# Attention and two expert layers on one core: the first expert layer of two tiles in one pass, tokens moving

## The chip, the cores and the metric

The kernel runs on one core of a Trainium2 chip. The metric is the time on the device in microseconds, the median of a few runs; lower is better. The core has TensorE (PE: matmuls, with PEld its weight loads, that is the loads of a matmul's stationary operand), VectorE (DVE), ScalarE (ACT), GpSimd (POOL) and SyncE (SP), which run their own instruction streams in order and wait for each other by semaphores.

## The reference

Attention over 2 x 8 heads, 768 tokens and 64 channels, with a causal window of 128 and 4 sink tokens, then a dense two-layer block (512 to 2048 to 512), then a layer of 8 experts, each token going to the one with the largest logit:

```python
x = attention(q, k, v).transpose(0, 2, 1, 3).reshape(1536, 512)
h = x @ w_in
x = (np.maximum(h, 0) + alpha * np.minimum(h, 0)) @ w_out
logits = x @ w_gate                       # 1536 x 8
expert_idx = np.argmax(logits, axis=1)
gate_w = softmax(logits)[n, expert_idx]
# each expert takes its tokens in order, up to capacity = 384
h = np.maximum(np.einsum('ecd,edf->ecf', disp, w1), 0.0)   # w1: 8 x 512 x 1024
y = np.einsum('ecf,efd->ecd', h, w2)                       # w2: 8 x 1024 x 512
out[i] = gate_w[i] * y[expert_idx[i], pos[i]]              # 0 for tokens over capacity
```

Everything is float32.

## The kernel before

**Arithmetic.** A float32 product is made of three matmuls in the chip's fp32r form: each operand is split in a high part (a cast by ACT) and a low part (the difference, by DVE), and `three` (L1064) adds high times high (L1067), high times low (L1068) and low times high (L1069). Transposes on PE go through `tr` (L1057), as do the matmuls of `keep_busy`, which have no use but to keep PE active.

**Stages.** Attention, the dense block and the router are interleaved until 405 us. Then comes the expert stage, the only one that the change touches.

**The expert stage.** An expert has up to three tiles of 128 token slots (TPE = 3); item i is tile j of expert e, i = 3e + j. How many tiles of an expert hold tokens is known only when the kernel runs: the counts of the experts are loaded into registers, and `Busy.over(e, j)` (L598) is a branch that runs its body if expert e has more than 128 j tokens. A tile goes through these steps:

- `gather` (POOL, L722) fetches its 128 rows from DRAM into a ring of GR = 5 slots. The gathers follow `X_ORDER`, in which the first tile of the next expert comes before the second and third tile of the present one.
- `slot_T` (PE) makes 4 transposes of 128 columns; `x_high` (ACT, L961) and `x_low2` (DVE, L1711) split the result of 512 columns into `eT`, which holds four tiles. Item 0 is split in halves (`first_x_high`, `first_x_low`).
- `expert_in` (PE) makes the 1024 hidden values of 128 tokens in two halves of 512 columns, tokens stationary and weights moving: 2 x 4 x 3 = 24 matmuls of 512 columns, into banks 0 and 1.
- `relu` (ACT, L976) writes both halves to `h_sb`, `hidden_T` (PE) transposes them with 8 transposes into banks 4 and 5, `hidden_high` (ACT, L984) and `hidden_low` (DVE, L1725) split them into `hT`.
- `expert_out` (PE) makes the output, 8 x 3 = 24 matmuls of 512 columns into bank 7; `scaled` (ACT, L992) multiplies it by the gate; `scatter` (POOL, L737) writes the rows to `out`.

PE's order for an expert with two or three tiles is `expert_in` of the first; `slot_T` for the next expert's first tile and this one's second; the last `expert_out` of the expert before (`last_of`); `hidden_T` of the first; then for the second and third tile `expert_in` ahead of the `expert_out` of the tile before. Expert 0 has its `slot_T` of items 3 and 1 between the halves of `expert_in`.

**The experts' weights.** An expert has 16 pieces of 128 x 512 (256 KB), 8 of w1 and then 8 of w2. SP loads them into a ring of STG2 = 11 stages (L500); `weights_high` (ACT, L788) and `weights_low` (DVE, L1432) split a piece into one of two halves of `wh` and `wl`, taken in turn by even and odd experts. `wait_half_free` (L769) makes a split wait until the expert two before has done with that layer. `some(lo, hi, e)` splits pieces lo to hi of expert e, on ACT and on DVE alike, and its place in each engine's program is written out by hand: both engines run strictly in the order of the text. A load waits until both splits of the piece that held its stage are done; the load of piece 14 of the experts also waits for the first gather (L581).

**The last item.** After the last `hidden_T` come `keep_busy(10)` and the last `expert_out`.

## Time and profile before

| | |
|---|---|
| median of 3 runs | 597.19 us (596.44 to 597.20) |
| the profiled execution | 596.42 us |
| its span, first to last instruction | 594.70 us |
| PE busy in the span | 578.6 us (97%) |
| ACT, DVE, POOL busy | 276.7, 359.1, 157.0 us |
| expert stage, first to last matmul | 412.50 to 586.09 us |
| PE busy from 412.5 to 586.0 | 173.19 of 173.50 us |
| mean granted clock of TensorE | 0.995 |

In the rows below, times are in us from the start of the span. "Idle" is an engine's idle time just before an instruction, with what ended it behind an arrow. A matmul is shown from its start to its modelled end, and neighbours overlap: what a matmul costs is read from start to start. A timeline row with "x8" stands for eight instructions in a row, from the start of the first to the end of the last.

### The profile page before, as it was taken

The page shows a single profiled execution, that of the slowest core. Times are in us where ns is not written, and L with a number is a line of the kernel's source. Part 1 is how long each engine was busy: PE and PEld are TensorE (multiplying, and loading weights), DVE is VectorE, ACT ScalarE, POOL GpSimd, SP SyncE. Part 2 cuts the span into 40 slices and gives each one's busy share as a digit, 9 for nine tenths or more (in the row PEclk, how much of TensorE's full clock was granted, in tenths as well). Part 3 has the DMA queues.
Part 4 walks back from the last instruction along what each step waited for, and adds up shares of the span by engine and source line. Part 5 has one row for each costly group of instructions (what it writes and reads, how often), then busy time and mean ns, then how long its engine had stood idle before and what let it go on. Part 6 is the DMA issues. An engine that isn't in the chain of part 4 may idle for free.

```text
span 594.7 us, 11492 instructions
## 1 busy us (share of the span) xinstructions
PE 578.6 (97%) x3819; PEld 490.5 (82%) x3819; DVE 359.1 (60%) x1060; ACT 276.7 (47%) x683; POOL 157.0 (26%) x253
## 2 busy tenths in 40 slices
PE   8999999999999999999999999998999999999994
PEld 7787888888888888888888899886888888888883
DVE  5878786575556555765656446456745387499210
ACT  5866554333343335333433121124846497599320
POOL 5423542222111222223122200005203162354001
PEclk9999999999999999999999999999999999999998
DMA  7536443001062302010000060017955679599000
GB/s 196 145 94 175 141 109 82 8 19 39 19 177 71 89 19 72 19 37 19 37 0 19 5 209 1 1 38 225 335 201 165 227 244 389 171 364 335 18 21 19
DMA packets 73351, 67.70 MB, mean 114 GB/s; under 512 B 42900, under 2 KB 49060, under 8 KB 73280
## 3 DMA queue, kind: packets, MB, share of 16 engines
q1 hardware_dynamic: 68464, 57.50, 30.4%
q0 software_dynamic: 3760, 9.03, 5.0%
q8 instruction: 40, 0.66, 0.4%
q10 hardware_dynamic: 1056, 0.26, 0.2%
q14 instruction: 31, 0.25, 0.1%
HBM read 58.01 MB, written 12.06 MB: 118 GB/s over the span
## 4 chain that ended last, share of the span: by engine, by line
PE 87%; DVE 6%; ACT 3%; issue 3%; POOL 0%; DVEq 0%; POOLq 0%; ACTq 0%
PE bank L1067 22%; PE bank L1069 22%; PE bank L1068 22%; PE bank L1057 11%; PE bank L1111 4%; PE bank L1142 4%; PE bank L1215 1%; ACT wh L788 1%; DVE fw L1659 1%; DVE fw L1664 1%; DVE wl L1432 1%; DVE fw L1475 1%; DVE rw L1453 1%; ACT rw L800 1%; PE bank L1157 1%
## 5 line engine op out<-in xcount | busy, mean ns | idle before, releaser
L1067 PE MATMUL bank<-wh,rw 128*128 128x512 f32 x416 | 167.1, 402 | 1.8 <-DVE rw L1670 1.6
L1069 PE MATMUL bank<-wh,rw 128*128 128x512 f32 x416 | 163.1, 392 | 0.0
L1068 PE MATMUL bank<-wl,rw 128*128 128x512 f32 x416 | 162.8, 391 | 0.0
L1067 PE MATMUL bank<-rw,wh 128*128 128x256 f32 x384 | 112.7, 294 | 0.0
L1069 PE MATMUL bank<-rw,wl 128*128 128x256 f32 x384 | 108.5, 282 | 0.0
L1068 PE MATMUL bank<-rw,wh 128*128 128x256 f32 x384 | 108.1, 282 | 0.0
L935 ACT CAST rw<-fw 128x256 fp32r<-128x256 f32 x95 | 38.6, 406 | 142.8 <-DVE fw L1664 139.6
L1069 PEld LDWEIGHTS bank<-wh,rw 128*128 128x128 f32 x416 | 78.1, 188 | 17.2
L1067 PEld LDWEIGHTS bank<-wh,rw 128*128 128x128 f32 x416 | 78.3, 188 | 15.7 <-DVE rw L1670 2.2
L1068 PEld LDWEIGHTS bank<-wl,rw 128*128 128x128 f32 x416 | 78.4, 188 | 12.4
L1432 DVE TENSOR_TENSOR wl<-fw,wh 128x512 fp32r<-128x512 f32 x120 | 77.1, 688 | 9.4 <-ACT wh L788 6.7
L1659 DVE TENSOR_SCALAR fw<-bank,alpha_sb 128x256 f32<-128x256 f32 x95 | 45.8, 482 | 55.0 <-PE bank L1069 54.6
L788 ACT CAST wh<-fw 128x512 fp32r<-128x512 f32 x127 | 72.7, 622 | 6.1 <-DMA fw<-in_moe_w_dram 4.4
L1067 PEld LDWEIGHTS bank<-rw,wh 128*128 128x128 f32 x384 | 72.5, 189 | 2.7 <-DVE rw L1513 0.2
L1068 PEld LDWEIGHTS bank<-rw,wh 128*128 128x128 f32 x384 | 72.5, 189 | 1.6
L673 POOL TENSOR_SCALAR fw<-fw,rinv 128x128 f32<-128x128 f32 (+1 forms) x88 | 57.7, 666 | 60.5 <-DVE rinv L1490 60.4
L1069 PEld LDWEIGHTS bank<-rw,wl 128*128 128x128 f32 x384 | 72.4, 188 | 0.0
L1670 DVE TENSOR_TENSOR rw<-fw,rw 128x256 fp32r<-128x256 f32 x95 | 42.6, 449 | 42.5 <-ACT rw L935 42.5
L1057 PE MATMUL bank<-ident,fw 128*128 128x128 f32 (+1 forms) x336 | 54.3, 281 | 1.0 <-DVE rw L1453 0.8
L826 ACT ACTIVATE fw<-fw,nmax 128x260 f32<-128x260 f32 (+2 forms) x96 | 46.6, 488 | 10.8 <-DVE nmax L1475 10.6
L666 POOL TENSOR_TENSOR fw<-fw,rinv 128x24 f32<-128x24 f32 x32 | 7.2, 226 | 162.2 <-DVE rinv L1490 162.2
L1475 DVE CUSTOM_DVE_ANT_0 fw<-bank,mask 128x260 f32<-128x260 f32 (+2 forms) x96 | 35.1, 402 | 22.7 <-PE bank L1111 18.3
(139 smaller groups left out, 697.5 us busy)
## 6 DMA issues: line engine op xcount, KB each, us to landing
fw<-in_moe_w_dram SPq DMA_DIRECT2D x95, 256.0 KB, 6.0
v_raw<-in_moe_w_dram SPq DMA_DIRECT2D x22, 256.0 KB, 6.0
fw<-in_moe_w_in_dram SPq DMA_DIRECT2D x16, 256.0 KB, 3.2
fw<-in_moe_w_out_dram SPq DMA_DIRECT2D x16, 256.0 KB, 2.8
y_scratch<-fw SPq DMA_DIRECT2D x12, 256.0 KB, 2.0
out_dram<-v_or_route SPq DMA_DIRECT2D x12, 256.0 KB, 3.4
v_raw<-in_v_dram SPq DMA_DIRECT2D x11, 256.0 KB, 3.3
o_sb<-in_q_dram SPq DMA_DIRECT2D x11, 256.0 KB, 3.2
```

The costliest lines, as they stand in the source:

```text
L673: pool.tensor_scalar(x, x, rinv[:, 2 * r + a:2 * r + a + 1], None, ALU.mult).then_inc(prob_normalised, 1)
L788: act.copy(wh[:, hf, col:col + PIECE], staged).then_inc(weights_high_split, 1)
L826: act.activation(prob[:, p % 3, a, 0:w], masked[:, p % 2, a, 0:w], ACT.Exp, bias=nmax[:, h:h + 1], scale=-1.0, accum_out=rsum[:, h:h + 1]) ...
L935: act.copy(g_hl[m % 2][:, 0, :], g_full[:, m % 2, :]).then_inc(activation_high_split, 1)
L1057: return pe.transpose(dst, src, ident[:, :])
L1067: pe.matmul(dst, ah, bh, start=start, stop=False, skip_group_check=True)
L1068: pe.matmul(dst, ah, bl, start=False, stop=False, skip_group_check=True)
L1069: return pe.matmul(dst, al, bh, start=False, stop=stop, skip_group_check=True)
L1432: dve.tensor_tensor(wl[:, hf, col:col + PIECE], staged, f32(wh[:, hf, col:col + PIECE]), ALU.subtract).then_inc(weights_low_split, 1)
L1475: dve.tensor_tensor_reduce(masked[:, p % 2, a, 0:w], S_BANK[a][:, 0:w], mask[:, m, 0:w], -SCALE, 3.0e38, ALU.add, ALU.min, nmax[:, h:h + 1 ...
L1659: dve.tensor_scalar(g_neg[:, :], hb, 0.0, alpha_sb[:, m % NF:m % NF + 1], ALU.min, ALU.mult).then_inc(negative_part_done, 1)
L1670: dve.tensor_tensor(g_hl[m % 2][:, 1, :], g_full[:, m % 2, :], f32(g_hl[m % 2][:, 0, :]), ALU.subtract).then_inc(activation_low_split, 1)
```

## The change

1. Where an expert has two or more tiles, the first layer of its first two is made at once and transposed: w1 stationary, the two tiles' tokens moving, 256 columns (`pair_in`). It makes 4 blocks b of 24 matmuls, each with 2 of the 8 groups of 128 hidden values, into banks 0, 1, 4 and 5. ACT takes relu and the high part in one instruction (`pair_high`), DVE the low part (`pair_low`). `relu` and `hidden_T` fall away for these two tiles; a third tile, and an expert with one tile, keep the old way.
2. Tiles are gathered, transposed and split in natural order, into slots of `eT` by parity of the expert. The next expert's first and second tile are transposed and split within the present one's work (`next_tile`, `next_second_tile`).
3. The last `expert_out` of an expert comes after the first block, or the first half, of the next expert's first layer.
4. Pieces of w1 are ordered by column half first. The places of `some` change.
5. Expert 0, with two tiles or more, now waits for two gathered tiles; the load of piece 14 waits for the second gather.
6. The last expert's own output follows in parts amid its `hidden_T`, or behind `keep_busy`.

The core of the diff, each engine's new order (PE's, ACT's and DVE's in turn):

```diff
+            def pair_in(e, b):
+                if b == 0 and e:
+                    pe.wait_ge(slot_x_low_split, TPE * e + 2)
+                at = 2 * (e % 2)
+                for f in (2 * b, 2 * b + 1):
+                    for kk in range(KC):
...
+                        r = three(PAIR_BANK[b][:, f % 2 * CW:(f % 2 + 1) * CW],
+                                  (wh[:, e % 2, col:col + P], wl[:, e % 2, col:col + P]),
+                                  (eT[:, at:at + 2, 0, cs], eT[:, at:at + 2, 1, cs]),
+                                  f % 2 == 0 and kk == 0, f % 2 == 1 and kk == KC - 1)
+                r.then_inc(expert_hidden_by_pe, 1)
...
             for e in range(E):
                 first = TPE * e
+                with busy.over(e, 1):
+                    if e == 0:
+                        slot_T(1)
+                        keep_busy(10, H_BANK[0])
+                    pair_in(e, 0)
+                with pe.Else():
+                    expert_in(first, 0)
                 if e:
                     busy.last_of(e - 1, expert_out)
                 with busy.over(e, 1):
+                    for b in range(1, 4):
+                        pair_in(e, b)
                     with busy.over(e, 2):
                         slot_T(first + 2)
+                        next_tile(e, 0)
+                    with pe.Else():
+                        next_tile(e, 1)
+                    next_second_tile(e)
                     expert_out(first)
                     with busy.over(e, 2):
+                        expert_in(first + 2, 0)
+                        expert_in(first + 2, 1)
+                        expert_out(first + 1)
+                        hidden_T(first + 2, 0)
+                        hidden_T(first + 2, 1)
...
                 with pe.Else():
+                    hidden_T(first, 0)
+                    expert_in(first, 1)
+                    if e + 1 < E:
+                        next_tile(e, 2)
+                        next_second_tile(e)
+                        hidden_T(first, 1, 4)
+                    else:
+                        expert_out(first, 2, range(0, 2))
+                        hidden_T(first, 1)
+                        expert_out(first, 2, range(2, NF2))
```

```diff
             for e in range(E):
                 first = TPE * e
                 if e == 0:
+                    with busy.over(0, 1):
+                        first_x_high(1)
+                    with act.Else():
+                        relu(0, 0)
                     some(W1, W1 + 4, 0)
                 else:
+                    with busy.over(e, 1):
+                        some(0, W1 - 2, e + 1)
                     with act.Else():
+                        some(0, 4, e + 1)
+                        relu(first, 0)
+                        some(4, W1 - 2, e + 1)
                     busy.last_of(e - 1, scaled)
                     some(W1 - 2, W1, e + 1)
                 with busy.over(e, 1):
+                    for b in range(4):
+                        pair_high(e, b)
+                        if e == 0:
+                            some(W1 + 4 + b, W1 + 5 + b, 0)
+                        elif b < 3:
+                            some(W1 + 2 * b, W1 + 2 * b + 2, e + 1)
                     with busy.over(e, 2):
                         x_high(first + 2)
+                        next_tile(e, 0)
                     with act.Else():
+                        next_tile(e, 1)
+                    next_second_tile(e)
+                    if e == 0:
+                        some(0, W1, 1)
+                    else:
+                        some(W1 + 6, W2, e + 1)
                     scaled(first)
                     with busy.over(e, 2):
+                        relu(first + 2, 0)
+                        relu(first + 2, 1)
                         scaled(first + 1)
+                        hidden_high(first + 2, 0)
+                        hidden_high(first + 2, 1)
...
+                    if e == 0:
+                        some(W1, W2, 1)
                 with act.Else():
+                    hidden_high(first, 0)
...
+                    relu(first, 1)
+                    next_tile(e, 2)
+                    next_second_tile(e)
+                    hidden_high(first, 1, 4)
```

```diff
                 with busy.over(e, 1):
+                    for b in range(4):
+                        pair_low(e, b)
...
                     with busy.over(e, 2):
                         x_low2(first + 2)
+                        next_tile(e, 0)
                     with dve.Else():
+                        next_tile(e, 1)
+                    next_second_tile(e)
+                    if e == 0:
+                        some(0, W2, 1)
+                    else:
+                        some(W1 + 6, W2, e + 1)
                     with busy.over(e, 2):
+                        hidden_low(first + 2, 0, 1)
+                        hidden_low(first + 2, 1, 1)
...
                 with dve.Else():
+                    hidden_low(first, 0, 2)
...
+                    next_tile(e, 2)
+                    next_second_tile(e)
+                    hidden_low(first, 1, 4)
```

## Rows read from the trace of the kernel before

**Rows 1.** The page: the chain that ended last, shares by engine.

```profile
PE 87%; DVE 6%; ACT 3%; issue 3%; POOL 0%; DVEq 0%; POOLq 0%; ACTq 0%
```

**Rows 2.** Busy time of each engine by stretch; all idle ends of PE.

```profile
412.50:586.00 173.50, 173.19 (x849) 144.16 (x847) 100.39 (x162) 107.74 (x202) 49.08 (x41) 1.00 0.63 220
481.00:505.90 24.90, 24.90 (x126) 20.76 (x123) 19.79 (x32) 20.48 (x39) 9.97 (x8) 1.00 1.00 351
...
PE bank L1057 <- ACT fw L976: 0.2, 1, 0.2
```

**Rows 3.** The chain, in order of time: groups of transposes on PE.

```profile
474.64 0.44 PE bank L1057 x4
...
511.58 0.44 PE bank L1057 x4
...
523.84 0.44 PE bank L1057 x4
...
542.53 1.31 PE bank L1057 x12
```

**Rows 4.** Groups by line, 412.5 to 586: matmuls of 512 columns.

```profile
L1067 PE MATMUL bank<-wh,rw 128*128 128x512 f32 x224 | 89.2, 398 | 0.1
```

**Rows 5.** Timeline around 440 to 447: matmuls, transposes, output evacuation, hidden split.

```profile
439.82 0.39 PE L1069 MATMUL bank<-wh,rw 128*128 128x512 f32 x1
...
443.22 0.39 PE L1069 MATMUL bank<-wh,rw 128*128 128x512 f32 x1
...
443.65 0.69 ACT L992 ACTIVATE o_sb<-bank,inv 128x512 f32<-128x512 f32 x1 [4.36 <-PE bank L1069]
...
444.24 1.06 ACT L984 CAST rw<-bank 128x512 fp32r<-128x512 f32 x2
...
444.85 1.29 DVE L1725 TENSOR_TENSOR rw<-bank,rw 128x512 fp32r<-128x512 f32 x2 [8.06 <-ACT rw L984]
```

**Rows 6.** Timeline of PE in the dense block: 12 matmuls of 256 columns.

```profile
252.14 0.28 PE L1067 MATMUL bank<-rw,wh 128*128 128x256 f32 x1
...
253.46 0.29 PE L1069 MATMUL bank<-rw,wl 128*128 128x256 f32 x1
```

**Rows 7.** Timeline, start of the expert stage: first tile, second and fourth tile.

```profile
411.49 1.25 PE L1057 MATMUL bank<-ident 128*128 128x128 f32 x10
...
412.50 0.48 PE L1067 MATMUL bank<-wh,rw 128*128 128x512 f32 x1
...
415.34 1.04 PE L1057 MATMUL bank<-ident,fw 128*128 128x128 f32 x8
...
416.73 1.29 DVE L1711 TENSOR_TENSOR rw<-bank,rw 128x512 fp32r<-128x512 f32 x2 [1.57 <-ACT rw L961]
```

**Rows 8.** Timeline: relu of expert 0's first tile, and who waits for it.

```profile
418.75 0.39 PE L1069 MATMUL bank<-wh,rw 128*128 128x512 f32 x1
...
419.18 0.60 ACT L976 ACTIVATE fw<-bank 128x512 f32<-128x512 f32 x1 [0.60 <-PE bank L1069]
...
419.83 1.09 PE L1057 MATMUL bank<-ident,fw 128*128 128x128 f32 x8 [0.25 <-ACT fw L976]
```

**Rows 9.** Timeline: five weight casts on ACT, five subtractions on DVE.

```profile
403.00 2.70 ACT L788 CAST wh<-fw 128x512 fp32r<-128x512 f32 x5
...
406.02 3.10 DVE L1432 TENSOR_TENSOR wl<-fw,wh 128x512 fp32r<-128x512 f32 x5
```

**Rows 10.** Timeline: the end, and TensorE's clock by stretch (column 1.00, 0.50).

```profile
577.95 0.39 PE L1069 MATMUL bank<-wh,rw 128*128 128x512 f32 x1
...
580.37 0.47 PE L1067 MATMUL bank<-wh,rw 128*128 128x512 f32 x1
...
588.00:589.00 1.00, 0.00 (x0) 0.00 (x0) 0.00 (x0) 0.00 (x0) 0.64 (x1) 1.00 0.00 0
589.00:590.00 1.00, 0.00 (x0) 0.00 (x0) 0.00 (x0) 0.00 (x0) 0.00 (x0) 0.50 0.59 240
```

**Rows 11.** Timeline of PE at the kernel's start, transposes at the lower clock.

```profile
1.59 2.40 PE L1057 MATMUL bank<-ident 128*128 128x128 f32 x10 [1.59 <-POOL ident L626]
```

More of the change, by code:

```diff
@@ L998, in _, with next_tile, next_second_tile @@
             busy.load(range(E))
-            first_x_high()
-            def second_tile(e):
-                with busy.over(e, 1):
-                    x_high(TPE * e + 1)
+            first_x_high(0)
+            def next_tile(e, skipped):
+                if e + 1 < E:
+                    x_high(TPE * (e + 1), skipped)
+            def next_second_tile(e):
+                if e + 1 < E:
+                    with busy.over(e + 1, 1):
+                        x_high(TPE * (e + 1) + 1)
             for e in range(E):
@@ L1029, in _ @@
                     with busy.over(e, 2):
                         x_high(first + 2)
+                        next_tile(e, 0)
                     with act.Else():
-                        busy.mark(slot_x_high_split, 1)
-                    some(split, split + 5, e + 1)
-                    relu(first + 1)
-                    some(split + 5, W2, e + 1)
+                        next_tile(e, 1)
[4 more added lines that the diff above has]
+                        some(W1 + 6, W2, e + 1)
@@ L1054, in _ @@
+                    if e + 1 == E:
+                        scaled(first, 2)
         @block.tensor
@@ L1386, in _, with next_tile, next_second_tile @@
+            def next_tile(e, skipped):
+                if e + 1 < E:
+                    slot_T(TPE * (e + 1), skipped)
+            def next_second_tile(e):
+                if e + 1 < E:
+                    with busy.over(e + 1, 1):
+                        slot_T(TPE * (e + 1) + 1)
             slot_T(0)
             keep_busy(10, H_BANK[0])
-            def second_tile(e):
-                with busy.over(e, 1):
-                    slot_T(TPE * e + 1)
             for e in range(E):
                 first = TPE * e
-                expert_in(first, (0,))
-                if e == 0:
-                    slot_T(TPE)
-                    second_tile(0)
-                expert_in(first, (1,))
+                with busy.over(e, 1):
[5 more added lines that the diff above has]
+                    expert_in(first, 0)
@@ L1732, in _, with next_tile, next_second_tile @@
             busy.load(range(E // 2))
-            first_x_low()
-            def second_tile(e):
-                with busy.over(e, 1):
-                    x_low2(TPE * e + 1)
+            first_x_low(0)
+            def next_tile(e, skipped):
+                if e + 1 < E:
+                    x_low2(TPE * (e + 1), skipped)
+            def next_second_tile(e):
+                if e + 1 < E:
+                    with busy.over(e + 1, 1):
+                        x_low2(TPE * (e + 1) + 1)
             for e in range(E):
```

338 lines of the change are left out of this document (162 added, 176 removed).

## The prediction

> **What bounds the kernel now.** I read the shares of the chain first, then the busy time by stretch, then the chain's groups of transposes, and last the timelines at the places that the change touches. The chain lies on PE for 87% [rows 1]. From 412.5 to 586.0 PE is busy in 173.19 of 173.50 us, and only one wait of 0.2 us is put down there [rows 2]. So in this stage every matmul taken from PE is gained and every new wait is paid in full. ACT and DVE have room on average (107.7 and 100.4 of 173.5 us), but not everywhere: from 481.0 to 505.9 they are busy for 20.5 and 19.8 of 24.9 us, with the DMA engines full [rows 2].
>
> How many tiles there are: 224 matmuls of each of the three kinds [rows 4] are 672, or 14 tiles of 48. The transposes tell which expert has how many [rows 3]: a group of 4 alone is the `slot_T` of the next expert's first tile where the present expert has no second one. These stand at 474.64, 511.58 and 523.84; the order of the blocks between makes them experts 2, 4 and 5, and the last, 7, has one tile as well. The group of 12 at 542.53 belongs to expert 6, with three tiles. That gives 3, 2, 1, 2, 1, 1, 3, 1: four pairs (experts 0, 1, 3, 6), four experts with one tile.
>
> **The change part by part**, by the profiled execution's time, 596.42 us, which is its span of 594.70 and 1.72 us around it. It lies 0.77 us under the median of 597.19; I add the sum to the median.
>
> *The pairs.* A matmul of 512 columns takes (443.22 - 439.82) / 15 = 0.227 us from start to start [rows 5], one of 256 columns (253.46 - 252.14) / 11 = 0.120 us [rows 6], more than half. Two tiles' first layer costs 48 x 0.227 = 10.9 us before and 96 x 0.120 = 11.5 us after. The 16 transposes that fall away cost 0.109 us each (1.31 / 12 [rows 3]), 1.74 us. A pair gains 1.74 - 0.62 = 1.1 us, four pairs 4.5 us. That the moving operand is now two pieces of 128 columns is not in the trace; the nearest row is the contiguous one, and I take it. On ACT two casts of about 0.6 us for a block become one, and DVE has as many instructions as before; one `pair_high` and `pair_low` (0.6 + 0.7 us) lie under the next block's 2.9 us, and the output sum reads block 3 only after 18 matmuls.
>
> By the Trainium skill, page "TensorE: Matmul & The Clock Gate", section "Back-to-back issue gap", a warm matmul costs its columns at 2.4 GHz plus about 2.5 ns, so 109 and 216 ns; by that a pair would lose only 0.1 us on matmuls, and the four pairs would gain 6.5 us rather than 4.5. The rows show 120 and 227 ns, some 13 ns over the columns, so the price of twice as many matmuls is taken from them.
>
> *The start.* PE did 10 spare transposes before the first sum, which began at 412.50 [rows 7]. Now `slot_T(1)` and 10 more spare ones (0.109 us each, with the step in and out 1.2 us) come between. The 4 transposes of tile 1 are only moved. So 1.2 us lost. Tile 1's splits (two halves, each a cast and a subtraction) fit under the spare transposes. The relu wait of 0.25 us at 419.83 goes [rows 8]. Sum +0.95.
>
> *Experts with one tile: a new wait.* Before, the next expert's tiles were transposed ahead of a whole output sum, 5.4 us of cover for their splits. In the new order `next_tile`, `next_second_tile` and the last four `hidden_T` are the last things that PE does before the next expert's first block, and that block needs the splits. Let M be the start of the last matmul of `expert_in(first, 1)`. PE goes on at M + 0.23 with 4 or 8 slot transposes and 4 hidden ones, so it could start the next block at M + 1.1 (4) or M + 1.55 (8). But ACT's relu runs from M + 0.43 to M + 1.04 [rows 8], and only then come its casts of the x tiles. In the trace, 8 slot transposes starting at 415.34 have both tiles split at 416.73 + 1.29 = 418.02 [rows 7], 2.68 us later; behind the relu that is about M + 3.05. Where the next expert has two tiles, experts 2 and 5, PE waits 1.5 us. Where it has one, expert 4, a single cast and subtraction remain, until about M + 2.45: PE waits 1.35 us in two portions (for the relu, then for the split). Together +4.35. Nothing on PE can go ahead: the waits are at the head of its queue, and ACT's relu can't start earlier.
>
> *Expert 0's third tile: another new wait.* On DVE, `some(0, W2, 1)` stands before `hidden_low` of item 2: 16 pieces of expert 1. On ACT the last 8 of them, `some(W1, W2, 1)`, stand behind `hidden_high` of item 2. So DVE can't begin the low parts of item 2 until ACT has first finished their high parts and then cast eight weight pieces. Let M be the last matmul of item 1's output sum. ACT: `scaled` from M + 0.43, both `hidden_high` from M + 1.02 to M + 2.08 [rows 5]; weight casts from then, DVE's subtractions from about M + 2.7 at (3.10 - 0.69) / 4 = 0.60 us each [rows 9] (ACT's take 0.52). The eighth is past at M + 7.5 and `hidden_low(2, 0)` ends at M + 8.2. PE has by then made 8 transposes and the first block of expert 1, 0.23 + 0.87 + 2.88 = 4.0 us, and wants item 2's output sum. It waits 4.2 us. The weights themselves are no part of it: they have been loading for 20 us.
>
> *Other places.* In an expert with two or three tiles the next tiles' splits have a whole output sum (5.4 us) as cover, and `hidden_T` of a third tile the 2.7 or 2.9 us of the next block; scaled, two casts and the first subtraction end at about M + 2.4 [rows 5], PE comes at M + 3.8. Nothing. The weight splits of experts 2 to 7 have 12 to 35 us for 16 pieces of 0.60 us; ACT and DVE are first through with w1 of the next expert in each case that I followed, the tightest being expert 5, where ACT is 2 us ahead. The w2 half comes free one half layer earlier than now. Nothing. The load of piece 14 starts when the second gather lands, some 1.8 us later; the piece is not cast for 8 us. On POOL the gathers of the natural order wait for the slot's transposes 5 back, as before; gather 18 is the tightest, issued about 10 us before it is wanted. Nothing.
>
> *The end.* From 577.95 to 580.37 [rows 10] PE made 8 transposes and 10 spare ones, 2.42 us. Without the spare ones and the wait, and with the transposes in two fours, 1.35 us is saved; the second four's splits (a cast and a subtraction, 1.3 us and the steps between) have six matmuls as cover, 0.25 us short. Sum -1.1.
>
> *Sum.* -4.5 + 0.95 + 4.35 + 4.2 - 1.1 = +3.9 us: **601.1 us**.
>
> **The rivals.**
>
> *A. TensorE's clock falls in the 4.2 us wait.* At the end of the kernel, the last matmul ends at 586.09 and the granted clock is 0.50 (1.2 GHz) from 589 on, 2.9 us later [rows 10]. The wait at expert 1 leaves PE idle for about 4 us, so it may go the same way; the three shorter ones should not. At the kernel's start PE ran 10 transposes at 2.40 / 10, double the later 0.109 [rows 11], and was at half speed for 3.7 us. That at half speed costs 1.9 us more: 603.0. Against it: a fall needs the idleness to lie well in the chip's own time, which the trace can't tell. The Trainium skill (same page, section "Part 1: The HAM clock gate") likewise says that the lower clock is the resting state and that activity lifts it, which the trace bears out at both ends.
>
> *B. The new waits don't show: faster.* If ACT's and DVE's work is not in front of PE as I follow it (the split chain done within PE's cover in all four places), 8.55 us fall away and the change gives 592.6. It decides at the cover: from 4.2 us more of it in expert 0 and 1.5 us in the others. For it: today PE waits for nothing [rows 2]. Against it: the orders are fixed by the text.
>
> *C. Only expert 0's wait is absent or half,* because DVE gets at item 2 sooner: 597 to 599.
>
> *D. The matmul with two moving pieces is slower.* 384 of them: each nanosecond over 120 is 0.38 us. At 130 ns it would be 604.9; below, at 107 (columns alone at the rows' full clock), 596.1. PE's weight loads overlap either way.
>
> **How the numbers follow.** Forecast 0.47, A 0.28, B 0.08, C 0.07, D 0.10 (mostly on the slow side). The range takes in A with a longer half speed and D's slow side in part, and C: 597.3 to 605.3. What a measurement of this kernel can tell from no change is about 0.2%, 1.2 us: faster 0.11, same 0.07, slower 0.82. The forecast's own range is 599.5 to 602.5.
>
> **What the profile would show.** For the pairs: 384 matmuls of 128x256 in the expert stage, 0.120 us from start to start, and 64 transposes fewer. For expert 0: one PE idle of about 4.2 us near 447 to 451, released by DVE's subtraction into the hidden values, with eight weight subtractions just before it. For the single experts: three idles of 0.9 to 1.5 us, released by DVE's subtraction of the x tile, and a short one by the relu. The first sum starts near 414.1, the last matmul ends near 590. The granted clock around 450 decides on A. The prediction is wrong if the idle at expert 0 is missing, or if the pitch of the new matmuls is off by 5 ns.

## The result and the profile after

The changed kernel takes **610.44 us** (median of 6 runs, 608.59 to 613.25) against 597.20 us for the kernel before in the same series (596.44 to 598.89): 1.0222 times as long, with a 95% interval of 1.0193 to 1.0250. The direction was as predicted. The size was not: +13.2 us instead of +3.9, outside the range. The profiled execution took 610.68 us, its span 609.0 us against 594.70. These two executions are 14.3 us apart, the medians 13.2; the parts below are those of the two executions.

The page of after, busy time and the chain's shares by engine:

```profile
PE 580.9 (95%) x3947; PEld 498.0 (82%) x3947; DVE 359.2 (59%) x1061; ACT 269.8 (44%) x668; POOL 154.9 (25%) x253
PE 83%; DVE 6%; ACT 4%; issue 4%; DMA 1%; POOL 0%; DVEq 0%; ACTq 0%; POOLq 0%
```

PE does hardly more work than before (580.9 us against 578.6); its share of the chain went from 87% [rows 1] to 83%. The time went into idleness. All waits of PE in the expert stage (instruction that waited, its releaser; total us, times, longest):

```profile
PE bank L1111 <- DVE rw L1797: 4.2, 1, 4.2
PE bank L1101 <- DVE rw L1782: 3.2, 2, 1.6
PE bank L1111 <- DVE rw L1782: 1.6, 2, 1.0
PE bank L1111 <- issue: 1.4, 2, 1.0
PE bank L1101 <- DMA fw<-y_scratch,mask: 0.8, 1, 0.8
PE bank L1101 <- issue: 0.5, 1, 0.5
PE bank L1101 <- ACT fw L993: 0.2, 1, 0.2
```

The last column is the longest single wait. "issue" is idle time that ends with no wait that the profile can name. One of its two waits on L1111, 0.97 us at 545.84, stands where the other pair of tiles has its wait for the split (it ends just behind the second tile's subtraction), and is counted with those below. One line stood there before, of 0.2 us [rows 2]. L1111 to L1113 are now the three matmuls of `three`, L1101 is `tr`; L1797 is `hidden_low`, L1782 `x_low2`, L982 `x_high`, L993 `relu`, L1504 and L807 the weights' subtraction and cast.

The clock, by windows (length, busy time and count of PE, PEld, DVE, ACT, POOL, then the granted clock, DMA share, GB/s):

```profile
450.00:453.50 3.50, 0.49 (x2) 0.48 (x3) 3.50 (x7) 3.50 (x8) 0.00 (x0) 1.00 0.95 284
453.50:457.00 3.50, 3.50 (x10) 2.71 (x10) 3.50 (x6) 0.58 (x2) 0.00 (x0) 0.51 1.03 342
...
487.50:491.00 3.50, 1.06 (x8) 0.86 (x8) 1.39 (x3) 1.90 (x5) 2.18 (x3) 1.00 0.39 128
491.00:494.50 3.50, 3.45 (x16) 3.45 (x17) 3.50 (x6) 3.50 (x8) 0.88 (x1) 0.51 0.81 133
...
542.20:545.60 3.40, 1.06 (x8) 0.86 (x8) 1.61 (x3) 1.79 (x5) 2.48 (x4) 1.00 1.06 404
545.60:549.10 3.50, 3.26 (x15) 3.26 (x16) 3.50 (x7) 3.50 (x8) 2.89 (x3) 0.52 0.71 226
```

Three times PE runs at 0.5 of its clock (1.2 GHz) for about 3.4 us, each time right after a stretch in which it was mostly idle. Before, the clock was full throughout this stage [rows 2].

What the span's +14.3 us consists of, read from start to start on PE in the two profiled executions:

| part | forecast, us | measured, us |
|---|---|---|
| pairs | -4.5 | -4.2 |
| start of the stage, without the relu wait | +1.2 | +2.1 |
| relu wait of expert 0 | -0.25 | -0.25 |
| expert 0's third tile | +4.2 | +4.3 |
| waits in the experts with one tile (2, 4, 5) | +4.35 | +7.0 |
| clock at half | 0 (rival A: +1.9) | +4.6 |
| PE held up at "issue", in three places (branches) | 0 | +1.5 |
| end | -1.1 | -0.95 |
| before the first `slot_T` of the stage | 0 | +0.6 |

The measured parts add up to 14.7, 0.4 more than the spans differ by. What comes before the stage isn't touched by the change: over the experiments below the first `slot_T` began between 410.8 and 412.3 us, so its 0.6 us is spread, not effect. The four latest of them (411.9 to 412.3) are those in whose traces the clock was at 0.5 for 3.4 us from about 403 on.

### The profile page after: what moved, and what is told of

It reads as the page before. It is cut to its first block, busy times and chain, and to the rows that moved or that the text cites. A ratio compares the mean times of both kernels' runs of the same rounds, so it can differ in the third digit from the quotient of the medians.

```text
span 609.0 us, 11675 instructions
## 1 busy us (share of the span) xinstructions
PE 580.9 (95%) x3947; PEld 498.0 (82%) x3947; DVE 359.2 (59%) x1061; ACT 269.8 (44%) x668; POOL 154.9 (25%) x253
## 4 chain that ended last, share of the span: by engine, by line
PE 83%; DVE 6%; ACT 4%; issue 4%; DMA 1%; POOL 0%; DVEq 0%; ACTq 0%; POOLq 0%
PE bank L1111 22%; PE bank L1113 21%; PE bank L1112 21%; PE bank L1101 9%; PE bank L1186 4%; PE bank L1155 4%; ACT wh L807 2%; PE bank L1259 1%; DVE fw L1731 1%; DVE fw L1736 1%; DMA fw<-y_scratch,mask 1%; DVE wl L1504 1%; DVE fw L1547 1%; DVE rw L1525 1%; ACT rw L819 1%
## 5 line engine op out<-in xcount | busy, mean ns | idle before, releaser
L1111 PE MATMUL bank<-rw,wh 128*128 128x256 f32 x512 | 150.7, 294 | 1.9 <-issue 1.0
L1111 PE MATMUL bank<-wh,rw 128*128 128x512 f32 x352 | 142.2, 404 | 7.1 <-DVE rw L1797 4.2
L1113 PE MATMUL bank<-rw,wl 128*128 128x256 f32 x512 | 145.9, 285 | 0.0
L1112 PE MATMUL bank<-rw,wh 128*128 128x256 f32 x512 | 145.7, 285 | 0.0
L1113 PE MATMUL bank<-wh,rw 128*128 128x512 f32 x352 | 138.7, 394 | 0.0
L1112 PE MATMUL bank<-wl,rw 128*128 128x512 f32 x352 | 138.4, 393 | 0.0
L1111 PEld LDWEIGHTS bank<-rw,wh 128*128 128x128 f32 x512 | 98.5, 192 | 5.3 <-issue 1.2
L1112 PEld LDWEIGHTS bank<-rw,wh 128*128 128x128 f32 x512 | 98.4, 192 | 1.7
L1113 PEld LDWEIGHTS bank<-rw,wl 128*128 128x128 f32 x512 | 98.3, 192 | 0.0
L1504 DVE TENSOR_TENSOR wl<-fw,wh 128x512 fp32r<-128x512 f32 x120 | 77.2, 688 | 29.7 <-ACT wh L807 28.7
L1111 PEld LDWEIGHTS bank<-wh,rw 128*128 128x128 f32 x352 | 66.7, 189 | 19.5 <-issue 5.2
L1113 PEld LDWEIGHTS bank<-wh,rw 128*128 128x128 f32 x352 | 66.4, 189 | 14.8
L1112 PEld LDWEIGHTS bank<-wl,rw 128*128 128x128 f32 x352 | 66.7, 190 | 10.2
L807 ACT CAST wh<-fw 128x512 fp32r<-128x512 f32 x127 | 72.5, 623 | 4.7 <-DMA fw<-in_moe_w_dram 3.4
L753 POOL DMA_INDIRECT out_dram<-o_sb,mask x22 | 25.7, 1167 | 116.5 <-ACT o_sb L1015 114.1
L845 ACT ACTIVATE fw<-fw,nmax 128x260 f32<-128x260 f32 (+2 forms) x96 | 46.8, 490 | 10.8 <-DVE nmax L1547 10.5
L1101 PE MATMUL bank<-ident,fw 128*128 128x128 f32 (+1 forms) x268 | 46.3, 284 | 4.1 <-DVE rw L1782 1.6
```

The costliest lines, as they stand in the source:

```text
L807: act.copy(wh[:, hf, col:col + PIECE], staged).then_inc(weights_high_split, 1)
L845: act.activation(prob[:, p % 3, a, 0:w], masked[:, p % 2, a, 0:w], ACT.Exp, bias=nmax[:, h:h + 1], scale=-1.0, accum_out=rsum[:, h:h + 1]) ...
L1101: return pe.transpose(dst, src, ident[:, :])
L1111: pe.matmul(dst, ah, bh, start=start, stop=False, skip_group_check=True)
L1112: pe.matmul(dst, ah, bl, start=False, stop=False, skip_group_check=True)
L1113: return pe.matmul(dst, al, bh, start=False, stop=stop, skip_group_check=True)
```

## The experiments

The runs are told in this order: a1 (DVE's order), a2 (spare transposes), a3 (early count), a4 (a1 and a3), b1 (next tiles earlier), b3 (old order), b4 (shorter bodies), c1 and c2 (marks forward, on b3 and on b1), c3 (no code for third tiles), c4 (second gather alone). "after" is the changed kernel.

The theory after the comparison: the pairs gain what was forecast, and the loss is four things, (1) DVE's order at expert 0, (2) the second tile of a next expert waiting for the first one's whole split, (3) the clock, which falls after both, (4) long branches on PE. The main rival for (1) and (2) was that these waits are only where the time shows: that the weights' splits or loads are too slow in the new order, so that a wait removed comes back elsewhere. The rival for (3) was that the clock costs nothing of its own.

### DVE's order at expert 0

```diff
                     if e == 0:
-                        some(0, W2, 1)
+                        some(0, W1, 1)
...
                         hidden_low(first + 2, 1, 1)
...
+                    if e == 0:
+                        some(W1, W2, 1)
```

> The changed kernel with one edit: on DVE the last eight weight pieces of expert 1 stand behind hidden_low of item 2, not ahead of it. Theory (the order on DVE makes PE's wait of 4.3 us at 448.6, and that wait brings the first fall of TensorE's clock, eight matmuls at 0.43 instead of 0.23 us): the wait and the fall at 453.6 go, 6.0 us less than the changed kernel's 610.4, 604.4 us. Rival (another work of ACT or DVE is next in line and ends only a little earlier, or the weights come too late for expert 1 or 2 then): less than 3 us of gain, 607 or more, with a new wait near 450 or 470.

Measured 604.45 us (603.09 to 606.82), 1.0118 [1.0096, 1.0139]: 6.0 us less than the change. The wait on L1797 is gone, and the clock no longer falls near 453. The splits of w2 that now come later on DVE delay nobody: the one new idle time that could be the rival's, 0.58 us at 469.3, ends with no weight split but 1.4 us after a packet of instructions landed (see c3). So the wait was the order of the text, not a lack of room on DVE. The double waits of the next tiles remain (3.4 us on L1101 in two), and with them both falls of the clock, from 484.2 to 491.0 and from 542.2 to 545.6.

### Filling the wait with spare transposes

The wait of 4.2 us stays, but PE makes 30 spare transposes in it:

```diff
                     pair_in(e, 0)
+                    if e == 1:
+                        keep_busy(30, H_BANK[1])
```

> The changed kernel with 30 spare transposes on PE (3.3 us) ahead of the output sum of item 2; the wait itself stays, since DVE ends when it did. Theory (the clock's fall costs 1.65 us for itself, and is brought by PE's idleness): no fall near 453, 608.8 us. Rival (the fall has another cause, such as the time since the kernel's start): still there, 610.4 us.

```profile
448.08 3.44 PE L1101 MATMUL bank<-ident 128*128 128x128 f32 x30
...
452.39 0.47 PE L1111 MATMUL bank<-wh,rw 128*128 128x512 f32 x1 [0.87 <-DVE rw L1799]
...
451.00:455.00 4.00, 3.13 (x17) 2.46 (x16) 4.00 (x8) 2.57 (x5) 0.00 (x0) 1.00 0.92 312
539.80:543.30 3.50, 1.06 (x8) 0.86 (x8) 1.78 (x3) 1.89 (x5) 2.89 (x3) 1.00 1.05 399
```

The first two lines are of the timeline (start, length), the others are windows. PE comes to the same matmul as late as before, 37.3 us behind the first sum, but the clock stays at 1.00, where after had 0.51. With the wait left bare (after, and a3 below) it fell; with the wait filled or gone (here and in a1) it did not. That shows the fall to be the idleness' doing and not the new matmuls'. The second window is the double wait at expert 5, with the same idle times as in after (1.61 and 0.96 us, PE busy for 1.06 of 3.5 us). In after the clock then fell, at 545.7; here it stayed at 1.00 until the last matmul, while at expert 2 it did fall, from 489.5 to 492.9. Over after, a1 and a2 the double wait brought a fall five times in six. The time, 609.12 us (606.21 to 614.22), 1.0222 [1.0160, 1.0285], is spread too widely to settle 1.6 us; what a fall costs stands on the windows and the starts of PE, not on this time.

### The count raised early

In after, `slot_T(i)` waits until `slot_x_low_split` is i - 2, since its PSUM bank was last used by item i - 3. Where an expert has one tile, the counts of its two missing tiles are added by `x_low2` of the next expert's first tile (`next_tile(e, 2)`). So for these experts the second tile's transposes wait for the first tile's whole split, though the bank has long been free. The timeline of after at expert 2:

```profile
486.81 0.60 PE L1101 MATMUL bank<-ident,mask 128*128 128x128 f32 x4
...
487.01 0.60 ACT L993 ACTIVATE fw<-bank 128x512 f32<-128x512 f32 x1 [1.67 <-PE bank L1113]
...
488.18 0.69 DVE L1782 TENSOR_TENSOR rw<-bank,rw 128x512 fp32r<-128x512 f32 x1 [1.93 <-ACT rw L982]
...
489.02 1.06 PE L1101 MATMUL bank<-ident,fw 128*128 128x128 f32 x8 [1.61 <-DVE rw L1782]
...
490.30 0.69 DVE L1782 TENSOR_TENSOR rw<-bank,rw 128x512 fp32r<-128x512 f32 x1 [1.43 <-ACT rw L982]
...
491.05 0.56 PE L1111 MATMUL bank<-rw,wh 128*128 128x256 f32 x1 [0.96 <-DVE rw L1782]
```

Transposes, relu, cast, subtraction, then all but the relu once more: two chains end to end, 2.6 us of idleness instead of 1.5. The edit lets DVE raise the two counts before it does the split:

```diff
                 with dve.Else():
...
-                    next_tile(e, 2)
+                    if e + 1 < E:
+                        busy.mark(slot_x_low_split, 2)
+                    next_tile(e, 0)
```

> The changed kernel with one edit on DVE: behind an expert with one tile the count of split x tiles is raised for the two tiles that are skipped before the next tile's subtraction, not with it. Theory (slot_T of the next expert's second tile waits for that count, and so for the first tile's whole split, which my prediction missed): the waits of 1.7 us between the two slot_T at 487 and 542 go, the ones at the next first block are 1.5 us as I had worked out; 2 x 1.4 us less, and 1.6 us more for each of the two clock falls at 491 and 546 that the shorter idleness spares: 604.4 to 607.6 us. Rival (the second slot_T waits for its gather or for ACT, and the count is met by then): no change, 610.4 us.

Measured 604.22 us (603.40 to 606.20), 1.0132 [1.0107, 1.0158]: 6.2 us less than the change. The timeline at the same place:

```profile
485.40 0.60 PE L1101 MATMUL bank<-ident,mask 128*128 128x128 f32 x4
485.83 1.07 PE L1101 MATMUL bank<-ident,fw 128*128 128x128 f32 x8
...
486.70 1.29 DVE L1782 TENSOR_TENSOR rw<-bank,rw 128x512 fp32r<-128x512 f32 x2 [1.60 <-ACT rw L982]
...
488.05 0.39 PE L1111 MATMUL bank<-rw,wh 128*128 128x256 f32 x1 [1.14 <-DVE rw L1782]
```

Both tiles' transposes run on without a gap, and one wait remains there, of 1.14 us; at expert 5 two remain, 0.69 us for the mark that raises the count and 0.96 us for the split. The two falls of the clock at 491 and 546 are gone with the double waits.

### Both

> The edits of a1 and a3 together. Theory (independent places on one path, PE): the gains add up, 6.0 plus 2.8 to 6.0 us: 598.4 to 601.6 us, with the granted clock full from the start to the last matmul. That is what the prediction had without the wait at expert 0: 597. Rival (something behind both takes over, such as the loading of weights, as PE comes to experts 4 and 5 earlier): over 603 us with waits for weights.

600.07 us (598.44 to 601.17), 1.0048 [1.0033, 1.0062]. The two gains alone were 6.0 and 6.2 us, 12.2 together; 10.4 came of both, so most of each is its own. a4's profiled execution reaches its first sum 1.9 us later than those of a1 and a3, which is about what is missing. From the start of the first matmul to the start of the last the stage now takes 173.45 us against 173.20 before and 184.23 in after. What a4 still lacks lies ahead of that: its first sum begins at 416.46, 4.0 us later than before. 1.0 us of this lies before the first `slot_T` (the clock was at half from 403.1 to 406.5, against the expectation of a full clock from the start), the rest in the longer start of the stage, with 1.2 us for the second gather.

### The next tiles earlier, within the single tile's work

a4's remaining waits are those of the next tiles' splits at the head of an expert. Here PE does `next_tile` and `next_second_tile` ahead of the second half of the single tile, so that 2.7 us of matmuls cover the splits:

```diff
                     hidden_T(first, 0)
+                    next_tile(e, 2)
+                    next_second_tile(e)
                     expert_in(first, 1)
                     if e + 1 < E:
-                        next_tile(e, 2)
-                        next_second_tile(e)
                         hidden_T(first, 1, 4)
```

> a4_both, and for an expert with one tile the next tiles are transposed and split ahead of the second half of its first layer, not behind it. Theory (the waits for the x splits, 1.2 us at experts 2 and 5 and 0.6 us at 4, are a matter of cover alone; the relu in front of hidden_T then stands bare, 0.85 us each): 3.0 us of split waits go, two relu waits of 0.85 and 0.4 us more at the third come, 0.9 us less than a4's 600.1: 599.2 us. Rival (relu and split are one chain and its length sets the time): 600.1.

Measured 606.73 us (604.92 to 608.27), 1.0152 [1.0120, 1.0183]: a miss by 7.5 us. PE's largest wait, next to 2.1 us for relus in three:

```profile
PE bank L1101 <- DVEq L632: 5.5, 2, 4.0
```

and the place of the longer, PE and then DVE:

```profile
537.83 1.08 PE L1101 MATMUL bank<-ident,mask 128*128 128x128 f32 x4 [3.98 <-DVEq L632]
...
532.77 1.89 DVE L1504 TENSOR_TENSOR wl<-fw,wh 128x512 fp32r<-128x512 f32 x3
...
536.33 0.69 DVE L1504 TENSOR_TENSOR wl<-fw,wh 128x512 fp32r<-128x512 f32 x1 [0.67 <-issue]
```

L632 is the mark, an instruction that only raises the counts. In DVE's order it stood behind eight weight pieces, and PE now came to it earlier than DVE. The clock fell twice, from 481.9 to 485.3 and from 536.5 to 543.3. This is the prediction's own error with the counts again, on another queue: where an instruction is moved ahead on one engine, every count it waits for must be moved on the engine that raises it.

### The old order for single tiles

Experts 2, 4 and 5 get the order of the kernel before: both halves, the next tiles' transposes, the output of the expert before, `hidden_T`. The core of the edit, on PE; ACT and DVE follow the same order:

```diff
                     expert_in(first, 0)
+                    if late(e):
+                        expert_in(first, 1)
+                        next_tile(e, 2)
+                        next_second_tile(e)
                 if e:
                     busy.last_of(e - 1, expert_out)
```

> a4_both, with the old kernel's order for the experts 1 to 6 where they have one tile: both halves of the first layer, the next tiles' transposes, the output sum of the expert before, then both hidden_T. Theory (all that the changed kernel lost at such experts is the missing cover of an output sum; the pairs themselves gain about 1.1 us each): all waits for x splits and relus go, PE then stands only at long branches: 600.1 - 1.2 - 1.2 - 0.6 - 0.3 - 0.3 = 596.5 us. Rival (weights for experts 5 and 6 come too late once PE is that early): PE waits for weights there, 598 or more.

603.85 us (602.22 to 604.28), 1.0109 [1.0083, 1.0135]: missed by 7.3 us.

```profile
PE bank L1119 <- DVEq L641: 4.9, 1, 4.9
PE bank L1119 <- DMA fw<-y_scratch,mask: 1.8, 2, 1.1
PE bank L1119 <- issue: 1.5, 1, 1.5
```

The mark again, behind six weight pieces; a gather that lands 1.1 us late; and 1.5 us of "issue". The clock was at half from 527.9 to 534.8. The relu waits of b1 and the tile splits' waits are gone, as expected.

### Shorter branch bodies

`over` is a branch: PE jumps over a body of code if the expert has too few tiles. In the kernel before PE's branches took 0.2 us in the middle, in after some took over 4 us. The branches of the expert stage on PE, of before and of after (count: shortest, median, longest in ns; first and last start):

```profile
L600 PEldq COMPARE_BRANCH  x52: 65/208/1290, 412.8 to 578.2; - x52
```

```profile
L618 PEldq COMPARE_BRANCH  x42: 65/150/4425, 411.4 to 586.9; - x42
```

The long ones of after take 4.42, 4.04, 2.95 and 2.14 us. PE shows idleness by them where its queued work is shorter; three places cost 1.5 us together, two of which are:

```profile
483.55 0.66 PE L1101 MATMUL bank<-ident,fw 128*128 128x128 f32 x4 [0.51 <-issue]
...
517.46 0.50 PE L1111 MATMUL bank<-wh,rw 128*128 128x512 f32 x1 [0.41 <-issue]
```

The first idea was that one jump's body is too long: behind `pair_in` stand 168 matmuls and transposes under one branch, where the kernel before had bodies of 60, 56 and 16. So the body behind `pair_in` was cut in three, each under a branch of its own:

```diff
                         pair_in(e, b)
+                with busy.over(e, 1):
                     with busy.over(e, 2):
                         slot_T(first + 2)
...
                     expert_out(first)
+                with busy.over(e, 1):
                     with busy.over(e, 2):
                         expert_in(first + 2, 0)
```

> b3_single, and on PE the one long body of an expert with two or three tiles is cut in three bodies behind three branches, with the same work in the same order. Theory (PE's idle times that the trace gives to no releaser, 0.5 to 1.9 us, are branches that jump over the long body, 4 to 5.7 us for one where the old kernel's took 0.2 to 0.4, more than the 3.6 us of work that PE has queued): the branches fall to 1.5 us or less, the idle times of about 2 us in all go: 2 us under b3, 594.5 us. Rival (the gaps come of fetching any code, however it is cut): the same idle times as b3, no gain.

604.38 us (603.50 to 607.76), 1.0142 [1.0105, 1.0179], no gain on b3, and the branches stay long (3.67, 3.18, 2.92, 2.39, 1.60 us):

```profile
L627 PEldq COMPARE_BRANCH  x58: 65/148/3670, 410.9 to 579.7; - x58
```

The longest fell from 5.49 to 3.67 us and PE's idle time at "issue" from 1.7 to 1.0 us, but a gather that came later (2.5 us of waits for 1.8) took that back. Cutting one body into several doesn't remove the price. The next suspect is how much code is jumped over in all.

### The marks and gathers brought forward

b3, with the mark first in DVE's order, the tiles' splits ahead of the last weight pieces on both engines, and the gather ahead of the scatters:

```diff
                         if late(e):
-                            some(0, W1 - 2, e + 1)
                             busy.mark(slot_x_low_split, 2)
+                            some(0, 4, e + 1)
                             next_tile(e, 0)
                             next_second_tile(e)
+                            some(4, W1 - 2, e + 1)
```

> b3_single with its three new waits taken away by order alone: on DVE the count for skipped tiles is raised before any weight piece, on ACT and DVE the x splits stand ahead of weight pieces 4 and 5, and on POOL the gather of the next but one expert's first tile goes ahead of the scatters. Theory (b3's 603.9 is made of a gather that came 1.4 us late, a count raised 5 us late behind weight pieces, and the clock's fall after it, 1.3 us; the order of the single tiles is right in itself): 596.3 us, no fall of the clock, PE's remaining idle times are the long branches and up to 1.2 us for weights at expert 4. Rival (DVE and ACT are short of time at experts 4 and 5 in this order, and the wait only changes its name): a wait of some us for weights or x splits near 525 to 532, over 600.

599.90 us (598.89 to 601.54), 1.0053 [1.0039, 1.0068]; expected was 3.6 us less. The marks' waits are gone (4 us gained on b3), but one transpose waits for its tokens, and the clock falls in that wait (527.2 to 530.6):

```profile
527.81 1.11 PE L1117 MATMUL bank<-ident,mask 128*128 128x128 f32 x4 [4.68 <-DMA mask<-y_scratch,mask]
...
520.59 1.54 POOL L748 DMA_INDIRECT mask<-y_scratch,mask  x1 [0.31 <-issue]
```

This gather of item 19 was issued 7.2 us before its rows were there. It can't be issued before the slot's earlier transposes and stands behind scatters, which wait for an expert's outputs: in b3's order those come later.

The same for b1, the mark at the start of an expert ahead of all weight pieces:

```diff
                 else:
+                    if e + 1 < E:
+                        with busy.over(e, 1):
+                            pass
+                        with dve.Else():
+                            busy.mark(slot_x_low_split, 2)
                     some(0, W1, e + 1)
```

> b1_moved with the count for skipped tiles raised on DVE before the weight pieces. Theory (b1 was slower than a4 only since that count came 1.7 and 4.2 us late in it, with two falls of the clock; cover for the split is what the single tiles lack): b1's 606.7 less 1.3, 3.9, and about 4 us for the clock: 597.6 to 599 us. Rival (the late count only hid that DVE itself is late with the x splits): the waits stay at the same places under the name of the x split, over 603.

599.27 us (599.15 to 599.45), 1.0037 [1.0023, 1.0052], 7.5 us less than b1. The waits that are left:

```profile
PE bank L1101 <- issue: 2.1, 4, 0.9
PE bank L1101 <- DMA fw<-y_scratch,mask: 1.5, 1, 1.5
PE bank L1101 <- ACT fw L993: 1.4, 2, 0.7
PE bank L1111 <- issue: 0.6, 1, 0.6
```

### The code for third tiles left out

c2, with the code of a third tile on PE only for experts 0 and 6, which have one. PE executes the same matmuls and transposes as in c2; only what is jumped over is less, 64 matmuls and transposes an expert, and 94 at the last (counted from the code; the expectation below says 80). It is valid for these inputs' counts alone:

```diff
-                    with busy.over(e, 2):
-                        slot_T(first + 2)
-                        next_tile(e, 0)
...
+                    if e in (0, 6):
+                        with busy.over(e, 2):
+                            slot_T(first + 2)
+                            next_tile(e, 0)
...
+                    else:
                         next_tile(e, 1)
+                        next_second_tile(e)
+                        expert_out(first)
```

> c2_moved_fed, and on PE the code of a third tile is left out for the experts 1, 2, 3, 4, 5 and 7, which have none with these inputs, so that the same instructions are executed, and the branch over the pair's body jumps over 80 matmuls and transposes less. Theory (a branch of PE takes 1.7 to 5 us, and so outlasts the work PE has queued, because its target lies too far ahead; cutting the body in three did not change that distance in all): the branches at experts 2, 4, 5 and 7 take under 1 us, as in the old kernel, the idle times without a releaser (0.2, 0.5, 0.8, 0.7 and 1.1 us in c2) go, 3 us less: 596.2 us. Rival (a taken branch to code that was never run costs that much at any distance, and the old kernel was lucky in its timing): the same branch times, 599.3 us.

**595.70 us** (595.09 to 598.21), 0.9973 [0.9958, 0.9987], 3.6 us less than c2, and the only design with c4 that beats the kernel before. In the two profiled executions 2.4 us of the gain lie behind the first sum, where c2 had 2.4 us of idle time at "issue"; another 1.5 us is the wait for the second gather, which c2's execution had and c3's had not, and which is no effect of the edit. c2's longest branch took 4.48 us; c3's are:

```profile
L618 PEldq COMPARE_BRANCH  x38: 65/70/2887, 411.1 to 571.2; - x38
```

Two long branches are left, against the expectation: 2.89 us at 510, hidden under PE's work, and 1.31 us at 571. No idle time stands at "issue". The waits and the clock over the stage:

```profile
PE bank L1101 <- ACT fw L993: 2.8, 3, 1.4
...
412.00:571.00 159.00, 156.16 (x924) 137.54 (x923) 99.06 (x162) 98.52 (x185) 46.10 (x41) 1.00 0.72 240
```

So leaving out the skipped code takes most of the long branches away, where cutting the body did not. But distance alone is not the price: the branch of 2.89 us that is left jumps over four transposes, those of expert 5's missing second tile, while the branches of experts 2 and 4 over 104 matmuls and transposes took 0.21 us each. The traces name the price. Every page lists a queue of the kind "instruction" (packets, MB, share of the DMA engines); here that of after and then of c3:

```profile
q8 instruction: 44, 0.72, 0.5%
...
q8 instruction: 40, 0.66, 0.5%
```

Its packets are of 16 KB: 40 in before, c3 and c4, 44 in every other run here. The times of these packets stand in the traces. From 405 us on the thirteen traces have 49 branches on PE of more than 0.5 us, and each of the 49 ended 1.2 to 1.5 us after such a packet had landed. The branch at 479.1 in after, for one, ended at 483.5; its packet ran from 481.2 to 482.1. All other branches took 0.42 us or less. A long branch is thus a wait for code, and with less code to skip fewer branches met one here (two in c3, four in c2). The Trainium skill, page "Runtime: NRT & Kernel Launch", section "Instruction fetch mechanics", has the mechanism: instructions are fetched ahead in sequence, and a taken branch to a target outside what is held must first have its code fetched. The traces agree with it by the packets' times; which branch will meet a missing piece of code was not worked out here.

### The second gather alone

c3, with the third gather held back until the second has landed, so that the second has the DMA engines to itself:

```diff
             def gather(k):
+                if k == 2:
+                    pool.wait_ge(tokens_gathered[1], 16)
```

> c3, and POOL issues the third gather only when the second has landed. Theory (the first slot_T of tile 1 waited 0 to 1.8 us for that gather in my runs, since the next gathers' packets share the DMA engines with it; PE needs it at once): the time from PE's first slot_T to the first sum is 3.0 us in each run, where it was 3.0 to 4.7, on average 0.9 us under c3. Rival (the lateness is in the gather itself, a packet of it or POOL's own work): the spread stays, no gain; in neither case does a later gather delay PE.

595.66 us (594.62 to 598.45), 0.9969 [0.9950, 0.9989]: the same as c3. From the first `slot_T` to the first matmul of the pair it is 3.08 us, 3.24 in c3. This decides nothing, since c3's profiled execution had little of the wait. Over all twelve profiled executions with the change that stretch is 2.98 to 4.74 us (4.02 in after), so the second gather's landing varies from execution to execution. Whether c4 mends that, one trace of it can't tell; the times show no gain.

## Why the prediction was right in direction and wrong in size

**The pairs: right.** The 96 matmuls of expert 0's pair:

```profile
415.70 0.36 PE L1111 MATMUL bank<-rw,wh 128*128 128x256 f32 x1
...
427.17 0.28 PE L1113 MATMUL bank<-rw,wl 128*128 128x256 f32 x1
```

(427.17 - 415.70) / 95 = 0.1207 us each, the pitch taken from [rows 6], so rival D (two moving pieces are slower) is out, below and above. -4.2 us for -4.5.

**Expert 0's third tile: right.** The step named the queue, the order and the length:

```profile
447.36 3.70 DVE L1504 TENSOR_TENSOR wl<-fw,wh 128x512 fp32r<-128x512 f32 x6 [11.34 <-ACT wh L807]
448.58 0.28 PE L1113 MATMUL bank<-rw,wl 128*128 128x256 f32 x1
...
452.17 1.29 DVE L1797 TENSOR_TENSOR rw<-bank,rw 128x512 fp32r<-128x512 f32 x2
453.01 0.47 PE L1111 MATMUL bank<-wh,rw 128*128 128x512 f32 x1 [4.15 <-DVE rw L1797]
```

DVE waits 11.34 us for ACT's casts, makes eight subtractions, and only then the low parts of the hidden values that PE wants: 4.15 us of idleness against 4.2. Rivals B and C fall with it, and the run with the other order on DVE shows the cause.

**Experts with one tile: mechanism half right, size wrong.** The waits are at the foreseen places (experts 2, 4 and 5), and the order relu, cast, subtraction is as said. Expert 4, with one next tile, cost 1.2 us for 1.35. But for experts 2 and 5 the step "8 slot transposes ... have both tiles split ... 2.68 us later" took the two tiles' transposes to run together, from [rows 7]. I read the waits of the moved steps only for their data, not for the count that says a bank is free, and missed that the skipped tiles' counts now come with the next tile's split. 2.9 us at each of the two, not 1.5: +7.0 instead of +4.35. The run with the early count showed it: at expert 2 one wait of 1.14 us stays, near the 1.5 worked out, in place of 1.61 and 0.96.

**Rival A: the right mechanism, bounded wrongly.** I gave it 0.28 with one fall of 1.9 us and said that "the three shorter ones should not" let the clock fall. It fell three times, twice after idle times of 1.6 and 1.0 us with eight transposes between, PE being busy 1.06 of 3.5 us. I had one row for what idleness does [rows 10], of 2.9 us without any work, and read it as a threshold for one idle time. The traces show that no single one of that length is needed: the double wait brought a fall at both its places in after and in the run with the other order on DVE, and at one of two in the run with the spare transposes. The rest of what decides it stays open; the prediction's own "against it", that the trace can't tell when a fall comes, held in this much. Together the falls took 4.6 us (1.6, 1.5, 1.5), about half of each 3.4 us at half clock.

**"Nothing" for branches: wrong, +1.5 us.** The prediction didn't weigh them at all. The trace of before had the hint, 52 branches on PE of up to 1.29 us; the diff puts all of a pair's work, third tile included, under one branch with others nested in it, 168 matmuls and transposes to jump over at once where the longest body was 60. What holds such a branch up is the fetch of the code behind it, by the packets' times above.

**The start: mis-sized.** +2.1 instead of +1.2, of which 0.8 us is the wait for the second gather:

```profile
411.68 0.60 PE L1101 MATMUL bank<-ident,fw 128*128 128x128 f32 x4
...
414.20 0.66 PE L1101 MATMUL bank<-ident,fw 128*128 128x128 f32 x4 [0.82 <-DMA fw<-y_scratch,mask]
```

Item 5 of the change says that expert 0 waits for two tiles; I costed only the transposes. **The end: right**, -0.95 for -1.1.

Added up, the measured parts of the two profiled executions are 10.8 us over the forecast's 3.9 (the medians 9.3): the clock 4.6, the double wait 2.7, the branches 1.5, the start 0.9, what comes before the stage 0.6, and 0.5 in small parts. The range was too narrow for one reason that they share: PE had no idle time [rows 2], so whatever the sum overlooked could only lengthen it, and the range was built from the terms that were seen.

## What to carry to other kernels

When a step is moved ahead on the bounding engine, list for each of its waits the instruction that raises the count, and where that one stands in its own queue: a count that carries skipped items, or a mark behind slow work, turned two of these orders into losses of 4 to 7 us against a4. Take the idle times that lie close together as one when asking whether TensorE's clock will fall, and give each fall its own term and chance. Where a branch lets an engine jump over much code, look in its trace for branches of some us, and for the instruction queue's packets beside them. Here the 4.2 us that the new first layer gains on PE was real in every version, but it only became visible once the code that branches jump over was shortened as well.

## What the runs showed of the hardware

- TensorE's clock went to 0.5 without complete idleness: in after it did so behind 3.5 us in which PE was busy for 1.06 us, and stayed there for about 3.4 us (6.8 to 6.9 us in a1, b1, b3 and b4, once each). In a2 the same pattern of 1.06 us in 3.5 left it at 1.00, and so did a window of 4.0 us with 3.13 us busy.
- A branch on PE took either 0.07 to 0.42 us or 0.7 to 5.7 us. Each of the 49 long ones ended 1.2 to 1.5 us after a 16 KB packet of the instruction queue had landed. The 16 matmuls queued on PE hid some 3.6 us of that.
- fp32r matmuls of 256 columns with new stationary operands each time start 0.1207 us apart, whether the moving operand is one piece or two of 128 columns.
- An indirect gather of 128 rows needed 7.2 us from its issue to PE's use of it while weights were being loaded (c1, 520.59 to 527.81).
